# Batch 2's router logits in groups of three and two tiles, with the router's weights stationary

**Profiler page.** The page is one execution under the profiler, slowest core; times in us unless marked ns, Lnnn a source line. Parts: engine busy times, 40 slices in busy tenths (PEclk is TensorE's granted clock), DMA queues, the critical chain, the costliest instruction groups (busy, mean ns, idle before and its releaser), DMA issues.

```text
span 570.3 us, 9963 instructions
## 1 busy us (share of the span) xinstructions
PE 553.3 (97%) x3614; PEld 486.5 (85%) x3615; DVE 221.7 (39%) x449; ACT 212.8 (37%) x400; POOL 209.2 (37%) x184
## 2 busy tenths in 40 slices
PE   8899999999999999999999999999999999999994
PEld 7468988999999888999999988888788878888883
DVE  4695465544457222223623242226758041500000
ACT  4586443444345111232222234240233433333441
POOL 6636543223665100021341307000236454644453
PEclk9999999999999999999999999999999999999998
DMA  9999942211541201021212024301247232211111
GB/s 210 211 218 229 206 106 57 58 39 38 185 130 60 89 37 38 19 75 38 72 58 75 2 76 164 110 20 38 77 161 270 102 114 70 74 62 49 37 38 39
DMA packets 86714, 53.43 MB, mean 94 GB/s; under 512 B 46479, under 2 KB 77199, under 8 KB 86672
## 3 DMA queue, kind: packets, MB, share of 16 engines
q1 hardware_dynamic: 84352, 45.52, 30.4%
q0 software_dynamic: 2320, 7.34, 4.0%
HBM read 46.56 MB, written 6.55 MB: 93 GB/s over the span
## 4 chain that ended last, share of the span: by engine, by line
PE 90%; SPq 2%; DVE 2%; ACT 1%; issue 1%; POOL 1%; DMA 1%; ACTq 0%; POOLq 0%
PE ps L957 12%; PE ps L959 12%; PE ps L958 12%; PE ps L1253 8%; PE ps L1255 7%; PE ps L1254 7%; PE ps L975 6%; PE ps L977 6%; PE ps L976 6%; PE ps L897 2%; PE ps L846 2%; PE ps L1279 2%; PE ps L884 2%; PE ps L870 1%; DMA vraw<-in_v 1%
## 5 line engine op out<-in xcount | busy, mean ns | idle before, releaser
L957 PE MATMUL ps<-xTh,wh 128*128 128x384 f32 x384 | 131.6, 343 | 0.0
L959 PE MATMUL ps<-xTh,wl 128*128 128x384 f32 x384 | 128.7, 335 | 0.0
L958 PE MATMUL ps<-xTl,wh 128*128 128x384 f32 x384 | 128.4, 334 | 0.0
L713 POOL TENSOR_TENSOR wl<-wraw,wh 128x1024 fp32r<-128x1024 f32 x24 | 59.0, 2459 | 169.3 <-ACT wh L1415 169.3
L957 PEld LDWEIGHTS ps<-xTh,wh 128*128 128x128 f32 x384 | 72.1, 188 | 1.7 <-DVE u L1751 0.6
L958 PEld LDWEIGHTS ps<-xTl,wh 128*128 128x128 f32 x384 | 72.2, 188 | 0.0
L959 PEld LDWEIGHTS ps<-xTh,wl 128*128 128x128 f32 x384 | 72.1, 188 | 0.0
L1428 ACT ACTIVATE th<-ps 128x384 f32<-128x384 f32 x48 | 23.5, 490 | 94.6 <-PE ps L959 94.6
L975 PE MATMUL ps<-woh,ah 128*128 128x512 f32 x144 | 56.9, 395 | 0.6 <-DVE acts L1760 0.6
L977 PE MATMUL ps<-woh,al 128*128 128x512 f32 x144 | 56.2, 390 | 0.0
L976 PE MATMUL ps<-wol,ah 128*128 128x512 f32 x144 | 56.1, 389 | 0.0
(11 more groups left out here) (240 smaller groups left out, 896.9 us busy)
## 6 DMA issues: line engine op xcount, KB each, us to landing
staged<-in_moe_w SPq DMA_DIRECT2D x24, 512.0 KB, 4.3
wraw<-in_moe_w_gate SPq DMA_DIRECT2D x24, 256.0 KB, 3.0
wraw<-in_moe_w_val SPq DMA_DIRECT2D x24, 256.0 KB, 3.4
vw<-in_v SPq DMA_DIRECT2D x20, 192.0 KB, 5.3
kraw<-in_k SPq DMA_DIRECT2D x12, 256.0 KB, 5.0
qraw<-in_q SPq DMA_DIRECT2D x12, 256.0 KB, 5.6
vraw<-in_v SPq DMA_DIRECT2D x6, 512.0 KB, 6.4
woraw<-in_moe_w_out SPq DMA_DIRECT2D x12, 256.0 KB, 4.5
```

The costliest lines, as they stand in the source:

```text
L713: pool.tensor_tensor(wl[:, r, :, :], wraw[:, r, :, :], wh[:, r, :, :].bitcast(F32), ALU.subtract)\
L957: pe.matmul(o, wh[:, n % 2, part, col], xTh[b][:, t, tok], start=(t == 0), stop=False)
L958: pe.matmul(o, wh[:, n % 2, part, col], xTl[b][:, t, tok], start=False, stop=False)
L959: mm = pe.matmul(o, wl[:, n % 2, part, col], xTh[b][:, t, tok], start=False, stop=(t == KT - 1))
```

**Starting point.**

| what | value |
|---|---|
| median of three runs | 573.02 us (571.25 to 573.18) |
| the profiled execution's own time | 572.11 us, span 570.3 us |
| PE (matmul) busy | 553.3 us, 97% of the span |
| PEld (weight load) busy | 486.5 us, 85% |
| DVE, ACT, POOL busy | 221.7, 212.8, 209.2 us (39%, 37%, 37%) |
| PE's share of the chain that ended last | 90% |
| granted TensorE clock, mean | 0.996 |

**Task.**

```python
# x: output of the gated projection, (1536, 512)
logits = x @ w_gate                         # (1536, 8)
e_idx = np.argmax(logits, axis=1)
probs = np.exp(logits - logits.max(-1, keepdims=True))
probs /= probs.sum(-1, keepdims=True) + 1e-09
gate_w = probs[np.arange(N), e_idx]
eom = 1.0 / (1.0 + np.exp(-(x @ w_output_gate)))   # (1536, 8)
for e in range(E):                          # each expert on its own tokens
    ...
    out[mask] = gate_w[mask, None] * eom[mask, e, None] * ye
```

**Change tried.** Tiles 6 to 10 are worked as two groups, (6, 7, 8) and (9, 10), in the manner of batch 1; tile 11 keeps the old form. The parts of a group are written to `TURN_B`, the bank that the turned tiles pass through, instead of to a bank of their own, and `add_parts_2` adds them. `x2T` holds three tiles instead of two, quarter by quarter, so that three tiles are one moving operand; `xs_first` and its two neighbours move up by 2 KB. The last turn inside the last projection comes one step (three matmuls) earlier, and the logits of tiles 9 and 10 no longer stand alone at two places but are finished after step 7.

```diff
     WO_RING = 6
     ROUTES = ((0, TPB), (TPB, NT - 1), (NT - 1, NT))
+    LOGITS = ((TPB, TPB + TPC), (TPB + TPC, NT - 1))
     assert D * 2 == P and DM == H * D == BANK and TPB % 2 == 0 and CHUNKS * BPC == NBLK
     assert HB == 2 and SLOTS % 2 == 0 and NT % 2 == 0 and E % 2 == 0 and PIECES % STAGES == 0 and PIECES1 == STAGES
...
         xTl = [at(f"xTl{b}", o + 12 * KB, [P, KT, S], F32R) for b, o in enumerate((X0, X1))]
         X2R = TPB
         x2 = at("x2", X0, [P, X2R, DM])
-        x2T = at("x2T", X0 + 12 * KB, [P, 2, KT, P])
+        x2T = at("x2T", X0 + 12 * KB, [P, KT, TPC, P])
         kx = at("kx", R, [P, PAIRS, WINS, SC])
         mask = at("mask", R + 23040, [P, 3, SC])
...
         th = at("th", T, [P, 2, CH])
         u = at("u", T + 3 * KB, [P, CH])
+        parts_2 = at("parts_2", T + 3 * KB, [P, TPC, P])
         past = at("past", T, [P, SLOTS, E])
         used_bef = at("used_bef", T + 1 * KB, [P, E, E])
         at_k = at("at_k", T + 3 * KB // 2, [P, E, E])
...
         staged = at("staged", GATE + 32 * KB, [P, STAGES, PIECE])
         xs = at("xs", ACTS + 32 * KB, [P, 2, DM])
-        xs_first = at("xs_first", X0 + 16 * KB, [P, DM])
-        xsTh_first = at("xsTh_first", X0 + 18 * KB, [P, KT, P], F32R)
-        xsTl_first = at("xsTl_first", X0 + 20 * KB, [P, KT, P], F32R)
+        xs_first = at("xs_first", X0 + 18 * KB, [P, DM])
+        xsTh_first = at("xsTh_first", X0 + 20 * KB, [P, KT, P], F32R)
+        xsTl_first = at("xsTl_first", X0 + 22 * KB, [P, KT, P], F32R)
         late = W2P[1] + 8 * W2E
         xsraw = at("xsraw", late, [P, KT, P])
         xsTh = at("xsTh", late + 2 * KB, [P, KT, P], F32R)
...
         fold_built = sem("fold_built")
         parts_done = sem("parts_done")
         parts_out = sem("parts_out")
+        parts_2_done = sem("parts_2_done")
+        parts_2_out = sem("parts_2_out")
         rt_filled = sem("rt_filled")
         rt_emptied = sem("rt_emptied")
         lg_done = sem("lg_done")
...
                 if t == 0:
                     pe.wait_ge(turn_emptied, len(TURN_ORDER))
                 need(pe, rt_emptied, t)
+                for i, (_, hi) in enumerate(LOGITS):
+                    if t == hi:
+                        pe.wait_ge(parts_2_out, i + 1)
                 for c in range(KT):
                     mm = pe.transpose(ps[:, TURN_B, c * P:(c + 1) * P], x2[:, t % X2R, c * P:(c + 1) * P], ident[:, :])
                 mm.then_inc(rt_filled, 1)
...
                     pe.matmul(ps[:, LG_B, t * 2 * E:(t + 1) * 2 * E], parts[:, t // TPC, t % TPC * P:(t % TPC + 1) * P],
                               fold[:, :], start=True, stop=True).then_inc(lg_done, 1)
-            def logits(t):
-                for i, (lo, _) in enumerate(ROUTES):
-                    if lo == t and i > 0:
-                        pe.wait_ge(oh_done, i)
-                        pe.wait_ge(z_done, 1)
+            def route_parts_2(i):
+                lo, hi = LOGITS[i]
+                pe.wait_ge(rt_emptied, hi)
+                for c in range(KT):
+                    mm = pe.matmul(ps[c * QUAD:(c + 1) * QUAD, TURN_B, 0:(hi - lo) * P], wr[:, c, :],
+                                   x2T[:, c, 0:hi - lo, :], start=True, stop=True)
+                mm.then_inc(parts_2_done, 1)
+            def add_parts_2(i):
+                lo, hi = LOGITS[i]
+                if i == 0:
+                    pe.wait_ge(oh_done, 1)
+                    pe.wait_ge(z_done, 1)
+                pe.wait_ge(parts_2_out, i + 1)
+                for t in range(lo, hi):
+                    mm = pe.matmul(ps[:, LG_B, t * 2 * E:(t + 1) * 2 * E], parts_2[:, t - lo, :], fold[:, :],
+                                   start=True, stop=True)
+                mm.then_inc(lg_done, hi - lo)
+            def logits_last():
+                t = NT - 1
+                pe.wait_ge(oh_done, 2)
+                pe.wait_ge(z_done, 1)
                 pe.wait_ge(rt_emptied, t + 1)
                 for c in range(KT):
-                    mm = pe.matmul(ps[:, LG_B, t * 2 * E:(t + 1) * 2 * E], x2T[:, t % 2, c, :], wr[:, c, 0:2 * E],
+                    mm = pe.matmul(ps[:, LG_B, t * 2 * E:(t + 1) * 2 * E], x2T[:, c, TPC - 1, :], wr[:, c, 0:2 * E],
                                    start=(c == 0), stop=(c == KT - 1))
                 mm.then_inc(lg_done, 1)
...
             pe.wait_ge(a_done, STEPS)
             project(TPB)
             for t in range(TPB + 1, NT):
-                def former():
-                    if t > TPB + 1:
-                        logits(t - 2)
-                    turn_x2(t - 1)
-                def latest():
-                    if t == NT - 1:
-                        logits(t - 1)
-                project(t, ((FT // 3 - 1, former), (2 * FT // 3 - 1, latest),
-                            (FT - 2, lambda: count_groups() if t == NT - 1 else None)))
+                hooks = [(2 if t == NT - 1 else FT // 3 - 1, lambda: turn_x2(t - 1))]
+                for i, (_, hi) in enumerate(LOGITS):
+                    if t == hi:
+                        at_1, at_2 = (5, 7) if t == NT - 1 else (FT // 2, FT // 2 + 3)
+                        hooks += [(at_1, lambda: route_parts_2(i)), (at_2, lambda: add_parts_2(i))]
+                        break
+                if t == NT - 1:
+                    hooks += [(FT - 2, count_groups)]
+                project(t, hooks)
             FIRST_H, FIRST_Y = HB * KT * 3, FK * 3
...
             first_hidden(0, 3)
             turn_x2(NT - 1)
             first_hidden(3, 6)
-            logits(NT - 1)
+            logits_last()
             first_hidden(6, 11)
             pe.wait_ge(oh_done, 3)
             pe.matmul(ps[:, RANK_B[2], 0:E], upper[:, :], oh[:, NT - 1, :], start=False, stop=False)
...
                 if t < TPB:
                     act.activation(x2T_all[:, :, tokens(t)], turned, ACT.Copy).then_inc(rt_emptied, 1)
                 else:
-                    need(act, lg_done, t - 1)
-                    act.activation(x2T[:, t % 2, :, :], turned, ACT.Copy).then_inc(rt_emptied, 1)
+                    if TPB + TPC <= t < NT - 1:
+                        act.wait_ge(parts_2_done, 1)
+                    act.activation(x2T[:, :, TPC - 1 if t == NT - 1 else (t - TPB) % TPC, :], turned, ACT.Copy)\
+                       .then_inc(rt_emptied, 1)
+                for i, (lo, hi) in enumerate(LOGITS):
+                    if t == hi - 1:
+                        act.wait_ge(parts_2_done, i + 1)
+                        if i > 0:
+                            act.wait_ge(lg_done, lo)
+                        act.activation(parts_2[:, 0:hi - lo, :],
+                                       ps[:, TURN_B, 0:(hi - lo) * P].rearrange("p (t n) -> p t n", n=P), ACT.Copy)\
+                           .then_inc(parts_2_out, 1)
             def copy_parts():
                 for i in range(CPB):
```

**Outcome.** The edit hardly moved the run time (-0.33%).

The changed kernel took 570.10 us (median of six runs, 569.81 to 570.97) beside 572.07 us for the kernel before (six runs, 571.25 to 573.18): ratio 0.9967, 95% interval 0.9954 to 0.998. That is 2.0 us less, with an interval of 1.1 to 2.6 us. Timed again in a later job (11 runs beside 23 of the kernel before) it was 571.14 us beside 571.83 us: ratio 0.9988, interval 0.9978 to 0.9997, 0.2 to 1.3 us less. The forecast was 571.1 us, 1.9 us less, in a range of 569.2 to 573.0 us.

The account below looks back on a forecast made before the run. The prediction took TensorE to bound the kernel: 4.8 us of single-tile logits removed, less 2.6 us of grouped work and 0.3 us of interruptions, makes 1.9 us less, 571.1 us, with a range of 569.2 to 573.0 us.

Parts of the forecast that it names:

- TensorE sets the time here: Whole kernel: TensorE busy 97% of the span, 90% of the chain; work removed in batch 2's projections comes off the end.
- ScalarE's new copies cost nothing: Batch 2's projections: what ScalarE does more should cost nothing, since TensorE bounds the kernel.
- The sum, 1.9 us less: TensorE in batch 2's projections: 4.8 us removed, less 2.6 us added, less 0.3 us for interruptions.
- the first term: Single-tile logits of tiles 6 to 10 removed: five at 0.97 us each, 4.8 us.
- The added work: Two grouped products and additions in batch 2's projections: 2.5 to 2.7 us, plus 0.3 us for interruptions.
- the additions: Additions of parts for five tiles on TensorE: five sixths of batch 1's 1.4 us, 1.2 us.
- three more interruptions: Projections' matmuls interrupted in nine places instead of six: 0.1 us for each of three more.
- the waits are covered: Turned tile's copy, 0.60 us, has three steps of about 1.2 us before the product; the parts' smaller copy has two.
- a step of three projection matmuls: TensorE's step between turn, product and additions in the projections: about 1.2 us each, as cover for ScalarE's copies.
- the way to the other side: Parts written into the turns' bank: TensorE waits for ScalarE, about 2 us per group, plus more switching; slower chance 0.05.
- The 574.5 us: Whole kernel's time if TensorE waits for ScalarE in both groups and the new products pay for more switching.

**Why the time fell in the predicted range, and which steps of the prediction were off.**

**The main cause.** The change makes the kernel faster because TensorE spends 1.33 us less on batch 2's logits between the projections' matmuls: the stretch from tile 6's turn to the end of the last projection's counts took 44.75 us before and 43.42 us after, and 43.42 us again in a second profile. The single-tile products of five tiles, 4.3 us of TensorE, became two grouped products and their additions, 2.9 us. TensorE was busy for 97% of the span, and what is added or taken in this stretch reaches the end. Adding work shows it: with the grouped matmuls issued twice the stretch grew by 2.25 us and the kernel took 572.44 us beside 571.82 us for the kernel before; with the old single-tile logits issued twice the stretch grew by 4.46 us and the kernel took 4.15 us more.

**That TensorE sets the time here, and ScalarE's new copies cost nothing: right.** TensorE had no idle time in the projections that the profile gives to another engine. The two new copies take 0.49 and 0.39 us and lie under projection matmuls.

**The sum, 1.9 us less: right in direction, 0.6 us too large.** The step that failed is the first term, 4.8 us for the five single-tile products, taken from busy time at 0.97 us each. A product's records cover 0.96 us, but the next matmul starts 0.80 us after the product does: busy time counts a tail that overlaps what follows. By the starts such a product cost 0.84 us when a turn followed it and 0.90 us when it stood alone (0.81 us and a longer step back into the projection), so the term is 4 x 0.84 + 0.90 = 4.3 us. The added work was forecast well in total: 2.6 + 0.3 = 2.9 us, against 0.98 + 0.76 us for the products and 0.66 + 0.45 us for the additions, 2.85 us, each with its way in and out. Within it the additions were too dear (1.2 us from busy time, 0.94 us bare by the starts). The forecast's 0.3 us for three more interruptions was about right as a difference: the four new ones cost 0.56 us in and out, and the old form's own cost 0.23 us, which stand in the 4.3 us above. 4.3 less 2.9 is 1.4 us, and the stretch shows 1.33 us.

**That the waits are covered: right, but with a wrong size of the steps.** The forecast took a step of three projection matmuls as 1.2 us, which is their busy time added up; they start 0.23 us apart, so a step is 0.7 us and every margin was little more than half of what it said. At the group of two the copy of the parts still ended 1.0 us before the additions needed it. With the additions put right behind the product, TensorE idled 0.70 and 0.50 us, the stretch was 44.64 us, and the kernel took 571.99 us beside 571.82 us: 0.1 us of the stretch's gain is left, and none in the time. So the way to the other side that the forecast named, TensorE waiting for ScalarE in both groups, is real, but it costs 0.5 to 0.7 us for a group and not 2 us, and it needs the cover taken away. The 574.5 us named for it did not follow from its own terms either: 571.1 us and twice 2 us are 575.1 us.

**The order of the work: no part in it.** The change also moved the last turn one step ahead. With that turn alone put back to its old place the stretch was 43.44 us and the kernel took 570.63 us beside 571.83 us, 1.2 us less (0.2 to 1.7 us).

**The time itself, 571.1 us in a range of 569.2 to 573.0 us.** The first measurement was 570.10 us, and 2.0 us below the kernel before, close to the forecast's 1.9 us; most of the distance between 571.1 and 570.10 us is that the kernel before itself came out lower than in the three runs at hand (572.07 against 573.02 us). That the 2.0 us met the 1.9 us so well is in part chance: the sum was too large by 0.6 us. Timed again, the same kernel was 0.7 us below the kernel before (0.2 to 1.3 us). The 1.33 us of the stretch lie inside the interval of the first measurement (1.1 to 2.6 us) and just above that of the second. With only the first group in the new form the stretch was 43.94 us, as its work says, 0.8 us less than before, while the median was 0.4 us below the kernel before: a gain of half a microsecond is not to be had from the medians here.

**What the first pair of profiles showed beyond the 1.33 us.** 0.9 us of the 2.2 us between the spans came from one place in the experts' part of the kernel before, where TensorE waited for GpSimd and one tile's step took 13.17 us instead of the usual 12.25 us. A GpSimd subtraction took 2.74 us there and a VectorE subtraction beside it 1.22 us. In each of the seven other profiles the same two took 1.63 and 2.32 to 2.33 us, the same sum of 3.96 us within 0.01 us, and TensorE did not wait. One of the seven is of the old form, with its logits issued twice, so the wait does not go with the form. Why GpSimd's was the slower one that once is open. The part ahead of the stretch is chance as well: in a second profile of the changed kernel TensorE waited 1.3 us at 77 us of the span behind a weights' transfer that landed about 2 us later, and the stretch began 1.7 us later.

**Why the grouped form is cheaper.** A single-tile product loads a full 128-column stationary tile eight times for 16 moving columns each; the grouped one loads 32 columns of weights and moves two or three tiles past them. The Trainium skill's page "TensorEngine Tiling (Array Packing)", section "When to Use Tiling", has this as a recipe: where the moving side is 32 wide, swap it with the stationary one and put four column tiles side by side. Here the moving side is 16 wide and the router's weights are held 32 wide. The trace agrees that it pays: bare products and additions for five tiles take 0.79 + 0.56 + 0.58 + 0.36 = 2.3 us by the starts, against 4.0 us for five single-tile products. The same page's section "PSUM Bottleneck" warns that the copies out of PSUM may become the limit; here TensorE waited for them only where the additions stood directly behind the product.

The Trainium skill's page "TensorE: Matmul & The Clock Gate", section "LDWEIGHTS", puts a weight load at its number of columns divided by 1.2 in ns, which for 128 columns is an estimate of 107 ns. The eight load records of a single-tile product last 0.19 us each and overlap; its eight matmul records start 0.10 us apart, a little below the page's figure, and 0.11 us apart where the same matmuls were issued a second time. That such a product goes by its loads fits this but was not tested by a run of its own.

**What to carry to other kernels.**

Small matmuls that load a full stationary tile for a few moving columns are worth turning round in groups, but only if other matmuls stand between the product, the copy of its parts and their addition; without them the waits took 1.2 of the 1.33 us back here. Price what goes between pipelined matmuls by the distance of the starts around it, including the longer steps around it (here about 0.1 us coming out, and 0.1 us going in for the 32-column products alone), and not by busy time. For gains of a few tenths of a per cent, compare the length of the stretch that was edited: here it repeats to 0.02 us, while the whole time moves by over 1 us with no edit at all. Before a difference outside the stretch is put down to the change, look for it in a third profile: the two waits that turned up here each stood in one profile alone.

**What the runs showed of the hardware that was not expected.**

- A product of four 32-column matmuls in float32 (eight records) took 0.79 us for 384 moving columns and 0.56 us for 256, by the starts: 1.4 times the time for 1.5 times the columns, so a smaller group is hardly dearer for each tile (0.26 against 0.28 us). What the smaller group pays more for is the way in and out.
- The second round of the same products in a row cost less than the first (1.43 us for two rounds of the three-tile product against 0.79 us for one), while a second round of the three-tile additions cost more (1.26 us for two against 0.58 us for one).
- The same subtraction on GpSimd (128 x 512, mean 1.36 us in the changed kernel) took 2.74 us once in the profile of the kernel before, and TensorE waited for it. The rows of GpSimd and VectorE in that kernel's timeline, and TensorE's behind them:

```profile
467.33 2.74 POOL L789 TENSOR_TENSOR xsTl<-xsraw,xsTh 128x512 fp32r<-128x512 f32 x1 [4.78 <-ACT xsTh L1606]
467.71 1.22 DVE L1989 TENSOR_TENSOR arena<-staged,arena 128x1024 fp32r<-128x1024 f32 x1
```
```profile
470.33 0.49 PE L1253 MATMUL ps<-arena,xsTh 128*128 x1 [0.64 <-POOL xsTl L789]
```

The same place in the changed kernel, where TensorE did not wait:

```profile
465.83 1.63 POOL L795 TENSOR_TENSOR xsTl<-xsraw,xsTh 128x512 fp32r<-128x512 f32 x1 [4.76 <-ACT xsTh L1645]
466.21 2.33 DVE L2028 TENSOR_TENSOR arena<-staged,arena 128x1024 fp32r<-128x1024 f32 x1
```

The two overlapping subtractions took 3.96 us together each time, split 2.74 and 1.22 us in one and 1.63 and 2.33 us in the other. VectorE's alone took 1.22 us in the step before, in both kernels.
